# A three-stage fp32 kernel on one core: where small operand work of GpSimd, VectorE and ScalarE is placed

### What does this kernel compute?

```python
def reference(...):
    # r, k, v, w: (4, 8, 768, 48); state: (4, 8, 48, 48)
    for t in range(S):
        cur = einsum('bhd,bhe->bhde', u[None] * kt, vt)
        y[:, :, t] = einsum('bhd,bhde->bhe', rt, state + cur)
        state = wt[:, :, :, None] * state + einsum('bhd,bhe->bhde', kt, vt)
    x = y.transpose(0, 2, 1, 3).reshape(3072, 384)
    h = x @ w_in                                    # 384 -> 1024
    solu = h * softmax(h)
    ln = (solu - mean) / sqrt(var + 1e-6) * g_ln
    x = ln @ w_mid                                  # 1024 -> 384
    return (sigmoid(x @ w_gate) * (x @ w_val)) @ w_out   # 384 -> 1536 -> 384
```

### Which lines change?

Six placements change. (1) The last two of the eight blocks of w_mid are scaled, rounded and split one step later than before. (2) Of the early weight sums, the operations on single blocks go from GpSimd to VectorE: slots 6 and 7's second addend and both operations of slot 14, between `lnt_lo_part(m, 1)` and `invert_sum(m)` of steps 6, 8, 10, 12 and 14. (3) The twelve sums of the first y go three to a step over four steps, before four to a step over three; their splits start a step later. (4) In the last unit before a change of super block, the three weight loads are issued at products 4, 6 and 9, before 2, 4 and 7. (5) For the first change two y sums instead of three are left to that unit, and none stands between the splits any more; unit 5 takes one sum. (6) A block of w_out is split in unit 4, before in unit 5.

```diff
-        SUMS_IN_UNIT = ({2: (0, 2), 3: (2, 3), 4: (3, 6), 6: (6, 8), 7: (8, 11)},
+        SUMS_IN_UNIT = ({2: (0, 2), 3: (2, 3), 4: (3, 6), 5: (6, 7), 6: (7, 9), 7: (9, 11)},
-        WO_IN_UNIT = {1: (0, 5), 2: (5, 6), 4: (6, 8), 5: (8, 9), 6: (9, 12)}
+        WO_IN_UNIT = {1: (0, 5), 2: (5, 6), 4: (6, 9), 6: (9, 12)}
...
@@ sync, change_super
-                    if p in (2, 4, 7):
-                        load_w_part(U, (2, 4, 7).index(p))
-                    if s == 1 and p in (5, 8, 10):
-                        i = SUMS_IN_UNIT[0][UNITS - 1][0] + (5, 8, 10).index(p)
+                    if p in (4, 6, 9):
+                        load_w_part(U, (4, 6, 9).index(p))
+                    if s == 1 and p in (3, 5):
+                        i = SUMS_IN_UNIT[0][UNITS - 1][0] + (3, 5).index(p)
                         store_sums(s, i, i + 1)
                     load_y_op(s, p)
...
@@ gpsimd, add_early
-                    pool.wait_ge(early_first_added, 2 * k + 1)
-                    add(early_lo_slot(k, 6), early_lo_slot(k, 6), raw[:, A20:A20 + 1, :])
-                    add(early_lo_slot(k, 7), early_lo_slot(k, 7), raw[:, A22:A22 + 1, :], ALU.subtract)\
-                        .then_inc(early_added, 1)
...
-                    add(early_lo_slot(k, 14), raw[:, A01:A01 + 1, :], raw[:, A00:A00 + 1, :], ALU.subtract)\
-                    add(early_lo_slot(k, 14), early_lo_slot(k, 14), raw[:, A10:A10 + 1, :], ALU.subtract)
...
@@ gpsimd, step
-                if k is not None or m >= FIRST_Y:
+                if m == 5 or k is not None or m >= FIRST_Y:
                     pool.wait_ge(ln_ready, 2 * (m - 2))
+                if m == 5:
+                    w_mid_lo_part(KF1 - 2)
+                    w_mid_lo_part(KF1 - 1)
...
-                elif FIRST_Y <= m < FIRST_Y + 3:
-                    for q in range(3):
-                        sum_first_y(4 * (m - FIRST_Y) + q)
-                elif FIRST_Y + 4 <= m <= TILES:
-                    y_lo_part(3 * (m - FIRST_Y - 4))
-                    y_lo_part(3 * (m - FIRST_Y - 4) + 1)
+                elif FIRST_Y <= m < FIRST_Y + 4:
+                    sum_first_y(3 * (m - FIRST_Y))
+                    sum_first_y(3 * (m - FIRST_Y) + 1)
+                elif FIRST_Y + 5 <= m <= TILES + 1:
+                    y_lo_part(3 * (m - FIRST_Y - 5))
+                    y_lo_part(3 * (m - FIRST_Y - 5) + 1)
...
-                if m in (3, 4):
+                if m == 3:
                     for i in range(KF1 // 2):
-                        w_mid_lo_part((m - 3) * (KF1 // 2) + i)
+                        w_mid_lo_part(i)
+                if m == 4:
+                    for i in range(KF1 // 2, KF1 - 2):
+                        w_mid_lo_part(i)
...
@@ gpsimd, value_unit
-                            if last_sum and p == 2:
-                                sum_y(s, end_sum - 1)
...
@@ scalar, step
                     lnt_hi_part(n, 0)
...
+                    if n == 4:
+                        w_mid_hi_part(KF1 - 2)
+                        w_mid_hi_part(KF1 - 1)
...
-                if n in (2, 3):
+                if n == 2:
                     for i in range(KF1 // 2):
-                        w_mid_hi_part((n - 2) * (KF1 // 2) + i)
+                        w_mid_hi_part(i)
+                if n == 3:
+                    for i in range(KF1 // 2, KF1 - 2):
+                        w_mid_hi_part(i)
...
@@ vector, new
+            def add_early(k):
+                raw = early_raw[k % 2]
+
+                def block(a):
+                    return raw[:, a:a + 1, :]
+
+                dve.wait_ge(early_raw_loaded[k % 2], 16 * (k // 2 + 1))
+                if k > 1:
+                    dve.wait_ge(w_stored[EARLY[k - 2]], 16)
+                nc.vector.tensor_tensor(early_lo_slot(k, 14), block(A01), block(A00),
+                                        ALU.subtract).then_inc(early_dve_first, 1)
+                dve.wait_ge(early_first_added, 2 * k + 1)
+                nc.vector.tensor_tensor(early_lo_slot(k, 6), early_lo_slot(k, 6), block(A20), ALU.add)
+                nc.vector.tensor_tensor(early_lo_slot(k, 7), early_lo_slot(k, 7), block(A22), ALU.subtract)
+                dve.wait_ge(early_dve_first, k + 1)
+                nc.vector.tensor_tensor(early_lo_slot(k, 14), early_lo_slot(k, 14), block(A10),
+                                        ALU.subtract).then_inc(early_dve_added, 1)
...
@@ vector, step
                     lnt_lo_part(m, 1)
+                k, part = early_unit(m)
+                if k is not None and part == 0:
+                    add_early(k)
                 if live(m, 2):
                     invert_sum(m)
```

More of the change, by code:

```diff
@@ L181, in attention_and_mlps @@
         early_added = sem("early_added")
+        early_dve_first = sem("early_dve_first")
+        early_dve_added = sem("early_dve_added")
         early_hi_made = sem("early_hi_made")
@@ L656, in add_early @@
                         .then_inc(early_first_added, 1)
-                    pool.wait_ge(early_first_added, 2 * k + 1)
-                    add(early_lo_slot(k, 6), early_lo_slot(k, 6), raw[:, A20:A20 + 1, :])
-                    add(early_lo_slot(k, 7), early_lo_slot(k, 7), raw[:, A22:A22 + 1, :], ALU.subtract)\
-                        .then_inc(early_added, 1)
                 elif part == 1:
                     add(early_lo_slot(k, 10, 2), twice(A21), raw[:, A22:A11 + 1, :])
-                    add(early_lo_slot(k, 12, 2), twice(A02), raw[:, A11:A10 + 1:2, :])
-                    add(early_lo_slot(k, 14), raw[:, A01:A01 + 1, :], raw[:, A00:A00 + 1, :], ALU.subtract)\
+                    add(early_lo_slot(k, 12, 2), twice(A02), raw[:, A11:A10 + 1:2, :])\
                         .then_inc(early_first_added, 1)
+                else:
                     pool.wait_ge(early_first_added, 2 * k + 2)
-                    add(early_lo_slot(k, 14), early_lo_slot(k, 14), raw[:, A10:A10 + 1, :], ALU.subtract)
-                else:
                     add(early_lo_slot(k, 10, 2), early_lo_slot(k, 10, 2), raw[:, A01:A20 + 1, :], ALU.subtract)
@@ L803, in step @@
                         early_lo_part(k, 2)
[L804 to L807, removed]
+                elif FIRST_Y <= m < FIRST_Y + 4:
+                    sum_first_y(3 * (m - FIRST_Y) + 2)
+                elif FIRST_Y + 5 <= m <= TILES + 1:
+                    y_lo_part(3 * (m - FIRST_Y - 5) + 2)
                 if live(m, 2):
@@ L853, in value_unit @@
                 if s < SUPERS:
-                    last_sum = s == 1 and u == UNITS - 1
-                    first_sum, end_sum = SUMS_IN_UNIT[s - 1].get(u, (0, 0))
-                    for i in range(first_sum, end_sum - last_sum):
+                    for i in range(*SUMS_IN_UNIT[s - 1].get(u, (0, 0))):
                         pool.wait_ge(product_done, PRODUCTS * U + 1)
@@ L966, in step @@
                     early_hi_part(k, 2)
-                if FIRST_Y + 2 <= n < TILES - 1:
-                    for p in range(3 * (n - FIRST_Y - 2), 3 * (n - FIRST_Y - 1)):
+                if FIRST_Y + 3 <= n < TILES:
+                    for p in range(3 * (n - FIRST_Y - 3), 3 * (n - FIRST_Y - 2)):
                         y_hi_part(p)
@@ L985, in early_hi_part @@
                 else:
-                    act.wait_ge(early_added, 2 * k + q)
+                    act.wait_ge(early_dve_added, k + 1)
+                    if q == 2:
+                        act.wait_ge(early_added, k + 1)
                     whole = early_plain[k % 2][:, ops, 1, :]
```

### What did one profiled run look like?

One profiled execution on the slowest core, in us unless ns is written; L12 is line 12 of the kernel. 1 busy time (PEld: TensorE's weight loads), 2 busy tenths in 40 slices (PEclk: granted clock), 3 DMA queues, 4 the chain that ended last, 5 costly groups with the idle time before them and its releaser, 6 DMA issues. The chain is left out here.

```text
span 771.3 us, 15513 instructions
## 1 busy us (share of the span) xinstructions
PE 743.7 (96%) x6082; PEld 617.4 (80%) x6082; DVE 592.8 (77%) x914; ACT 315.9 (41%) x590; POOL 370.2 (48%) x362
## 2 busy tenths in 40 slices
PE   7998999999999999999999999899999989999997
PEld 7777888888878888878878887588888768888886
DVE  6898889888878888755768686767868676776864
ACT  2383444444423545445333444534223452432322
POOL 5687888889788567603445546702212360000000
PEclk9999999999999999999999999999999999999999
DMA  8742545855664424342374368456543643542202
GB/s 272 218 150 83 165 148 185 285 184 164 250 218 133 145 83 144 122 157 93 108 308 146 145 218 303 161 225 231 192 151 130 249 161 142 188 161 103 102 1 82
DMA packets 40456, 129.34 MB, mean 168 GB/s; under 512 B 4416, under 2 KB 10176, under 8 KB 39744
## 3 DMA queue, kind: packets, MB, share of 16 engines
q1 hardware_dynamic: 40384, 128.36, 48.0%
HBM read 97.41 MB, written 30.93 MB: 166 GB/s over the span
## 5 line engine op out<-in xcount | busy, mean ns | idle before, releaser
L1513 PE MATMUL product_ps<-y_ops,w_ops 128*128 128x512 f32 x360 | 144.9, 402 | 8.0 <-DVE snaps L1349 3.5
L1514 PE MATMUL product_ps<-y_ops,w_ops 128*128 128x512 f32 x360 | 140.4, 390 | 0.0
L1515 PE MATMUL product_ps<-y_ops,w_ops 128*128 128x512 f32 x360 | 140.3, 390 | 0.0
L1513 PEld LDWEIGHTS product_ps<-y_ops,w_ops 128*128 128x128 f32 x360 | 67.5, 188 | 34.3 <-DVE gates L1349 7.2
L1349 DVE TENSOR_TENSOR snaps<-snaps,product_ps 128x512 f32<-128x512 f32 x96 | 63.4, 684 | 38.1 <-PE product_ps L1515 37.3
L1515 PEld LDWEIGHTS product_ps<-y_ops,w_ops 128*128 128x128 f32 x360 | 67.6, 188 | 14.4
L1028 ACT ACTIVATE gates<-gates 128x512 f32<-128x512 f32 x72 | 45.1, 632 | 78.5 <-DVE gates L1349 78.0
L1514 PEld LDWEIGHTS product_ps<-y_ops,w_ops 128*128 128x128 f32 x360 | 67.6, 188 | 11.5
L1349 DVE TENSOR_TENSOR snaps<-product_ps,snaps 128x512 f32<-128x512 f32 x72 | 49.5, 691 | 35.2 <-PE product_ps L1515 34.3
L602 POOL TENSOR_TENSOR y_ops<-y_ops_plain,y_ops 128x512 fp32r<-128x512 f32 x45 | 60.8, 1373 | 31.3 <-ACT y_ops L976 16.6
L1513 PE MATMUL mlp_ps<-lnt_hi,w_mid_hi 128*128 128x384 f32 x184 | 67.0, 364 | 0.0
(11 more groups left out here) (132 smaller groups left out, 1766.8 us busy)
## 6 DMA issues: line engine op xcount, KB each, us to landing
vrk_sb<-in_vrk SPq DMA_DIRECT2D x24, 672.0 KB, 6.2
w_ops<-w_scratch SPq DMA_DIRECT2D x21, 768.0 KB, 4.7
w_ops<-w_scratch SPq DMA_DIRECT2D x21, 640.0 KB, 7.2
rk_sb<-in_rk SPq DMA_DIRECT2D x24, 448.0 KB, 4.9
w_ops<-w_scratch SPq DMA_DIRECT2D x21, 512.0 KB, 5.7
w_scratch<-early_w_ops SPq DMA_DIRECT2D x5, 1920.0 KB, 8.1
y_sum_scratch<-y_stage SPq DMA_DIRECT2D x22, 256.0 KB, 5.0
y_ops_plain<-y_sum_scratch SPq DMA_DIRECT2D x22, 256.0 KB, 5.2
```

Of the source, the lines that this page charges most:

```text
L1513: nc.tensor.matmul(out_ap, hi, w_hi, start=first, stop=False, skip_group_check=skip_group_check)
L1514: nc.tensor.matmul(out_ap, hi, w_lo, start=False, stop=False, skip_group_check=skip_group_check)
L1515: return nc.tensor.matmul(out_ap, lo, w_hi, start=False, stop=last, skip_group_check=skip_group_check)
```

### How fast was the old version?

| what | value |
|---|---|
| time, median of 3 (lowest to highest) | 774.88 us (773.9 to 775.98) |
| profiled execution | 773.04 us, span 771.3 us |
| granted TensorE clock, mean | 0.996 |
| PE busy | 743.7 us (96%) |
| DVE busy | 592.8 us (77%) |
| POOL busy | 370.2 us (48%) |
| ACT busy | 315.9 us (41%) |
| DMA | 129.34 MB, 168 GB/s |

### What was predicted before the run?

TensorE was taken to bound the kernel, busy for 743.7 of 771.3 us, so only shorter idle stretches pay. The terms summed as 774.9 - 1.8 - 0.8 - 0.6 = 771.7 us, with a range of 769.2 to 774.6 us.

### Faster or slower?

The kernel now needs 1.2% more time.

The changed kernel took 783.12 us (median of 4 runs, 782.26 to 788.05) against 774.71 us for the kernel before; the ratio is 1.012, with a 95% interval of 1.0076 to 1.0165. The forecast was 771.7 us with a range of 769.2 to 774.6.

The account below looks back on a forecast made before the run.

Parts of the forecast that it names:

- The step that failed: Early steps: four short VectorE operations in each of five steps, 0.2 us each in idle time; counted nothing, give or take 1 us.
- The way to the other side: Four VectorE operations beside GpSimd take over 1 us a step, delay y_sb in five steps: 776 us; chance of slower 0.06.
- GpSimd's relief: Early sums: GpSimd, which runs late in those five steps, is relieved by the moved operations; nothing counted for it.
- The w_mid part: Fifth step: four ScalarE operations of about 0.5 us less free most of TensorE's 2.50 us idle; counted 1.8 us.
- The first y sums: At 220 to 224 us: one GpSimd sum less beside VectorE's scans shortens TensorE's wait by 0.5 to 0.7 us; counted 0.8.
- The late load: At the first y sums: the part of TensorE's wait that comes from a late load was not expected to shorten.
- Whether the clock still falls: At the first y sums: the clock was 0.78 and 0.79 over 8 us; whether it still falls was left open.
- The first change of super block: One GpSimd sum less lets the splits come earlier and disturbs VectorE less; counted 0.6 us of TensorE's waits.
- the second change: Second change of super block: only the order of loads moves, while its waits are for GpSimd and VectorE; counted nothing.
- The other terms together: All but the early sums: w_mid 1.8 us, first y sums 0.8 us, first change of super block 0.6 us.

### Why was the prediction wrong?

**The main cause.** Four small VectorE additions were put in front of y_sb in five steps. All four read both operands from SBUF while GpSimd does the same. Three of them wait until a GpSimd instruction ends and so take 0.83 to 1.10 us, where the work itself takes 0.28. VectorE reaches y_sb some 2.3 us later (3.0 us, less the 0.67 us that was idle there), TensorE waits 2.06 to 2.56 us in each of these steps, and after three of the five waits its granted clock fell to 1.2 GHz for some microseconds, at 1.3 us each. The stretch of ten steps grew from 139.6 to 152.5 us. With these additions back on GpSimd and the rest of the change kept, the kernel took 768.8 us. With only these additions moved, it took 787.8 us against 773.7. With them at the same place but with one operand from PSUM (so that it computes other sums), it took 765.7 us.

**The step that failed: the four short operations in each of five steps, estimated at 0.2 us each where VectorE otherwise idles, were counted as nothing, give or take 1 us.** No trace shows 0.2 us as the duration of one: even undisturbed it is 0.28 us (0.2 us from start to start). The term was mis-sized because GpSimd works through its four 1.0 to 1.2 us multiplications in just that stretch. It measured 12.9 us in the trace of the whole change and 14.1 us when moved alone, and 14.4 us lie between the changed kernel (783.1 us) and the one with the additions put back (768.8).

The trace of before had a sign of it: the scan that makes q_sb, with both inputs in SBUF, took 1.24 us in some steps and up to 1.94 in others, while lnt_lo, which reads one operand from PSUM, took 0.67 to 0.69 us whatever GpSimd did. The Trainium skill, page "SBUF — State Buffer", section "Who interferes with whom", says that a VectorE instruction with two SBUF inputs contends with a GpSimd instruction that reads SBUF, that the port they share is locked exclusively, and that one SBUF input, outside the modes that use both ports, does not contend. By that rule, an addition that finds the port taken waits for the end of a GpSimd instruction, and one with a PSUM operand does not. The traces agree on both: the three long additions end 0.15 us behind an instruction of GpSimd, and with the PSUM operand all 20 took 0.28 us.

**The way to the other side was named, but too small and too unlikely.** It was that these operations, run beside GpSimd, take over 1 us a step and delay y_sb, which ends at 776 us, with a chance of 0.06 for slower. The mechanism was this one. The size was 2.3 us a step and not 1, and the clock came on top: the waits of 0.5 us in the trace before left it at 1.00, those of over 2 us did not in three steps of five. What VectorE loses ahead of y_sb goes to TensorE nearly in full, since VectorE has hardly a gap from the scans to y_sb but the one for the exponent.

**GpSimd's relief was real, but the same term hid it.** It was said that GpSimd runs late in these steps and is relieved, and nothing was counted for that. In the kernel before it shows one step later: VectorE waited 0.91 and 0.61 us for GpSimd, its scans for g_sb and q_sb took 3.25 us together (1.32 and 1.93), and TensorE waited 0.56 us for y_sb. With the additions taken from GpSimd and one operand from PSUM, those waits are gone and the scans take 2.97 us. Three lines of the kernel before, and the transposition of y in the same step with the PSUM operand:

```profile
109.86 0.55 DVE L1178 TENSOR_REDUCE factors<-vrk_sb 128x8 f32<-128x384 f32 x1 [0.91 <-POOL vrk_sb L798]
111.49 1.50 DVE L1185 TENSOR_SCALAR work<-work,stats 128x512 f32<-128x512 f32 x2 [0.61 <-POOL stats L810]
122.81 0.55 PE L1647 MATMUL xt_ps<-ident,y_sb 128*128 128x128 f32 x3 [0.56 <-DVE y_sb L1166]
...
119.92 0.55 PE L1676 MATMUL xt_ps<-ident,y_sb 128*128 128x128 f32 x3
```

With the PSUM operand the ten steps took 136.8 us, 2.8 us less than before. That is the relief without the harm, and it is about the 3.1 us by which that kernel (765.7 us) is ahead of the one with the additions on GpSimd (768.8), though the intervals of their ratios to the kernel before overlap (0.9863 to 0.9941, and 0.9899 to 0.9957).

**The w_mid part was right, and larger than counted.** Delaying two blocks of w_mid was counted at 1.8 us. TensorE's wait in the fifth step went from 2.50 us to nothing and the step from 17.06 to 14.61 us, so 2.45 us, and the four kernels that have it all show it (14.61 or 14.62 us) while the one without it does not (17.05).

**The first y sums, spread over four steps in place of three, were counted at 0.8 us, and this isn't borne out.** TensorE's wait in the first of these steps was 1.82 us before, and 1.52, 2.45, 2.85 and 1.84 us in the four traces with the new order. The late load that the prediction left out of its count rules there: VectorE waits 0.84 to 2.20 us for wq_sb in all four, and 1.02 us before. Less that lateness, TensorE's wait is 0.80 us before and 0.73 us in the other trace with the old order, and 0.56 to 0.91 us in the four with the new one. VectorE's scan for q_sb, still beside the second y sum, still takes 1.92 us. Whether the clock still falls had been left open. It fell there before and not in the changed kernel, so that the nine steps up to the last transposition took 122.0 us in place of 124.4. But the kernel with only the weight sums moved, with the old order of the y sums, took 122.5 us for them too, and the three others 122.3, 122.9 and 124.8. So that gain can't be put down to the new order.

**The first change of super block was counted at 0.6 us, and whether it gave that is not settled.** TensorE's waits for snapshots and y operands there fell from 3.4 to 2.3 us, and from the last transposition of y to the end the traces take 440.4 us before and 439.0 after. But the kernel with the weight sums put back took 440.5, as much as the one without this part (440.3), and the two other variants 439.3 and 439.2. At the second change the waits stayed at 2.6 us, as forecast.

**The other terms together gained more than was counted.** The forecast for them was 3.2 us. With the weight sums left on GpSimd, the rest of the change was 0.9928 (0.9899 to 0.9957) of the kernel before, or 3.3 to 7.8 us faster. w_mid is the largest share that the traces show, 2.45 us; how the rest divides is not settled, so it is in part luck that the sum without the failed term lies so near.

### What carries over to other kernels?

Before work is moved from GpSimd to VectorE, look at what GpSimd does at the very moment, and at where each operand lies: a two-operand SBUF instruction of 0.28 us can cost as much as the rest of GpSimd's instruction, and three of the four in a row did here. If VectorE is in front of TensorE there, put the moved work behind the result that TensorE waits for; the same four additions behind y_sb cost nothing that could be measured (768.4 us against 768.8 with them on GpSimd). And price a wait of TensorE of about 2 us as more than its length, since the clock may fall after it.

### What did the runs show of the hardware that was not expected?

**A small operation can be longer than a large one.** The 128x128 additions took up to 1.10 us, twice as long as the 128x384 y_sb with a PSUM operand (0.55 us). A chain of such short instructions moves at GpSimd's pace: beside three GpSimd instructions of 1.1 to 1.2 us each, three of the four additions waited for an end and one slipped through, in each of five steps. It also goes the other way: where VectorE's additions came first, GpSimd's addition on 128x1 elements took 0.94 to 1.23 us in place of 0.55.

**The clock falls after some 2 us waits and not after others.** In the changed kernel it fell after waits of 2.06, 2.30 and 2.30 us, and the steps after 2.56 and 2.27 us show no loss (13.72 and 13.73 us). With only the weight sums moved it fell after 1.99, 2.06, 2.27 and 2.30 us, and not after another wait of 2.30. The same length of wait can end either way.

**TensorE stopped once with nothing to wait for.** In the profiled execution of the kernel with the sums back on GpSimd, from its timeline:

```profile
175.24 0.43 PE L1633 MATMUL scores_ps<-vrk_sb,scores_sb 64*64 64x48 f32 x8
178.53 0.67 PE L1633 MATMUL scores_ps<-vrk_sb,scores_sb 64*64 64x48 f32 x8 [2.85 <-issue]
```

The gap of 2.85 us lies in the middle of a run of equal matmuls and has no releaser. Behind it the granted clock is 0.50 to 0.55 for over 4 us, and the step took 18.72 us in place of 14.33. The profile of the variant with the sums behind y_sb has the same gap at the same place (2.95 us, a step of 18.67 us), and both profiled executions are at the slow end of their runs (776.3 of 766.8 to 776.3, and 775.8 of 765.8 to 775.8). The two other experiments' traces and those of before and after do not have it. A late load of instructions is a guess that no run tested, and little speaks for it: in the 12 us around the step the DMA queues for instructions moved 0.04 MB, and 0.03 MB in the trace of before, which has no gap. The cause stays open.
